# Two 64-column value products in place of one 128-column product, and one cast for a pair of heads

## The chip, the cores and the metric

The program runs on one core of one Trainium2 chip. The metric is the device time of one execution in microseconds (us). The engines are TensorE (PE; its weight loads are shown apart as PEld), VectorE (DVE), ScalarE (ACT), GpSimd (POOL) and SyncE (SP), which issues the transfers.

## The reference

Attention with a window and some global keys, then two feed-forward layers (the functions are cut to what is computed):

```python
def _attn_ref(q, k, v, n_global, n_local):         # q, k, v: batch 2, heads 8, sequence 768, head 64
    scores = scale * np.matmul(q, k.transpose(0, 1, 3, 2))
    keep = is_global | is_local                     # 8 global keys, the last 96 keys
    bias = -slopes[:, None, None] * dist[None, :, :]
    scores = np.where(keep, scores + bias, -1000000000.0)
    a = np.exp(scores - np.max(scores, axis=-1, keepdims=True))
    a = a / (np.sum(a, axis=-1, keepdims=True) + 1e-09)
    return np.matmul(a, v)

def reference(...):
    x = attn_out.transpose(0, 2, 1, 3).reshape(B * S, H * D)    # 1536 tokens x 512
    x = (s * relu(x @ w_in) ** 2 + b) @ w_out                   # w_in 512 x 2048, w_out 2048 x 512
    return relu(x @ moe2_w_in) ** 2 @ moe2_w_out
```

## The kernel before

**The work.** Everything that the feed-forward layers multiply is split in two: a rounded part (`hi`, type float32r) and the rest (`lo`), and a product is taken as hi·hi + lo·hi + hi·lo. The attention's transposes and value products are plain float32.

Attention goes by pairs of heads: 12 tiles of 128 tokens times 4 pairs are 48 pairs, numbered n. A pair's keys are 256 columns for each head (its own tile of 128 keys, and 128 that come before it), so its probabilities are 512 columns.

**The lead.** The first 16 pairs (`LED` = 16, four tiles) are done by themselves at the start. Pair 16 is begun in the lead too; from it on the "scaled" form below is used.

**Rounds with attention.** The first layer works on blocks of 512 tokens. A block is 16 steps, each with 128 of the 2048 inner columns. The 32 pairs 16 to 47 are woven into the 32 steps of the first two blocks: one pair in each step. The order on TensorE is written out by hand in `step` and is in a usual step s:

1. `score_products(n)`: 4 float32r matmuls of 256 columns into `ps_s` (lines 556 and 558);
2. `weigh_scaled(n - 1)`: the value product of the pair before, into `ps_b` (line 576);
3. `up`: 12 float32r matmuls of 512 columns into `ps_h` (lines 631, 639, 644);
4. `down_hi(s - 1)`: 8 such matmuls into `ps_y` (lines 659, 661);
5. `transpose_scaled(n)`: 4 float32 transposes of the scaled probabilities into `ps_b` (line 567);
6. `down_lo(s - 1)`: 4 matmuls (line 667).

At a change of block ("boundary") the order is scores, value product, down, and `up` with the transposes inside it. There is also the last pair's value product, without scores, at the start of the third block.

**What surrounds the value product.** ScalarE copies the transposed probabilities from `ps_b` to `probs_t` (line 935) and signals `pt_copied`, for which the value product waits. The transposed probabilities lie as four blocks of 128 columns, in the order (own keys, head 0), (own keys, head 1), (keys before, head 0), (keys before, head 1). A pair's values are stored as [64 columns of head 0, 64 columns of head 1] for each of the two key groups. The product's stationary operand is both heads' 128 value columns, the moving one both heads' 256 probability columns; so of each 128 x 256 result only two 64 x 128 blocks are used (`out_of_head`), and the other half pairs one head's values with the other's probabilities. It signals `pv_ready`.

ScalarE then makes the hi part of x (line 945) and VectorE the lo part (line 1205), in two instructions each, one for each head. The transposes of the next pair write the same bank `ps_b`, and wait for `xp_lo_done`. Loads of later values wait for `pv_ready` on SyncE's queue.

On ScalarE a step goes: wout_hi cast (line 999), x_hi (945), exponentials (915, 919), win_hi cast (909), relu (1023), square (1029), copy of the transposed probabilities (935). On VectorE: negated scores (1169), x_lo (1205), split of the next pair's q and k (1154, 1156), inverse sums (1195), scaling (1199), then g_hi, g_f32 and g_lo of the layer (1468, 1472, 1475). GpSimd makes k_lo, wout_lo and win_lo (lines 1611, 1629, 1623).

**After.** The third block and the whole second layer have no attention in them; the second layer uses other products (lines 856 to 858). The branch for other windows (`general_attention`) is not run with these inputs.

Of the kernel before, what the change touches and what calls it, by code (L numbers as in the profile page):

```python
# [7 lines left out]
ALU = mybir.AluOpType  # L8
# [6 lines left out]
P = 128  # L15
# [4 lines left out]
VB = 66  # L20
# [3 lines left out]
def block_mixed_stack(nc, B, H, S, D, F, qk_in, v_in, w_in, sb_in, n_in, ident_in, out):  # L24
# [12 lines left out]
    HP = H // 2  # L37
    NPAIRS = NT * HP
    STEPS = FC
    NG = STEPS // 4  # L40
# [16 lines left out]
    with ExitStack() as ctx:  # L57
        def sb(name, shape, dt=F32):
            return ctx.enter_context(nc.sbuf_tensor(name, shape, dt))
# [4 lines left out]
        def sem(name):  # L64
            return ctx.enter_context(nc.semaphore(name))
# [5 lines left out]
        def attention_sb(name, shape, dt=F32):  # L71
            return attention_scope.enter_context(nc.sbuf_tensor(name, shape, dt))
# [6 lines left out]
        x_hi = sb("x_hi", [P, KC * T], F32R)  # L79
        x_lo = sb("x_lo", [P, KC * T], F32R)  # L80
# [29 lines left out]
        probs_t = attention_sb("probs_t", [P, 2, 4 * P])  # L110
# [127 lines left out]
        xp_hi_done = sem("xp_hi_done")  # L238
        xp_lo_done = sem("xp_lo_done")
# [9 lines left out]
        def wait(eng, semaphore, count):  # L249

            if not (isinstance(count, int) and count <= 0):
                eng.wait_ge(semaphore, count)
# [5 lines left out]
        def tile_of(u, g):  # L258
            return LEAD + NG * u + g
# [60 lines left out]
        def layer_of(u):  # L320
            return 0 if isinstance(u, int) and u < L2 else 1

        def tokens_of(u):

            return ((u - layer_of(u) * L2) * CT, CT)
# [14 lines left out]
        def is_first(g):  # L340
            return isinstance(g, int) and g == 0

        def pair_work(u, g, j, attention):


            new = attention and u < L2 - 1 and not (u == 0 and is_first(g) and j == 0)
            pending = new or (attention and u == L2 - 1 and is_first(g) and j == 0)
            return new, pending, pending and is_first(g) and j == 0
# [10 lines left out]
        def scaled(n):  # L359
            return n - LED  # L360

        def x_of_head(x, tile, j, h):
            return xt_part(x, tile)[h * D:(h + 1) * D, j]

        def out_of_head(bank, h):
            return bank[h * D:(h + 1) * D, h * P:(h + 1) * P]

# [3 lines left out]
        def place(n):  # L373
            return n % PLACES
# [8 lines left out]
        def led_values(n):  # L383
            return values[:, place(n)]
# [7 lines left out]
        def x_part(x, k, tokens):  # L392

            return x[:, bass.ds(tokens[0] + k * T, tokens[1])]
# [5 lines left out]
        def xt_part(x, tile):  # L400

            return x[:].rearrange("p (k n) -> p k n", n=T)[:, :, bass.ds(tile * P, P)]
# [120 lines left out]
        def _(pe):  # L523
# [21 lines left out]
            def score_products(n, j, bank):  # L545

                pe.wait_ge(qk_hi_done, split(n))
                pe.wait_ge(q_lo_done, split(n))
                pe.wait_ge(k_lo_done, split(n))

                pe.wait_ge(probs_scaled, 2 * scaled(n))
                slot = j % 2
                for h in range(2):
                    o = blocks(bank, h)
                    q = qk_hi[:, slot, h * P:(h + 1) * P]
                    nc.tensor.matmul(o, q, window(qk_hi[:, slot], h), start=True, stop=False)
                    k = k_lo[:, slot].rearrange("p (s h n) -> p h s n", s=2, n=P)[:, h]
                    last = nc.tensor.matmul(o, q, k, start=False, stop=True)
                last.then_inc(scores_ready, 1)
# [11 lines left out]
            def weigh_scaled(n, j, bank, v):  # L571

                pe.wait_ge(pt_copied, n + 1)
                for seg in range(2):
                    first = 2 * seg * VB + VB - D
                    last = nc.tensor.matmul(bank[:, 0:2 * P], v[:, first:first + 2 * D],  # L576
                                            probs_t[:, j % 2, 2 * seg * P:(2 * seg + 2) * P],
                                            start=(seg == 0), stop=(seg == 1))
                last.then_inc(pv_ready, 1)

            def transpose_probs(n, j, bank, first_tile=False):
# [33 lines left out]
            def up(u, s, g, j, attention=0, between=lambda: None):  # L615

                tokens = tokens_of(u)

                wait(pe, relu_done, s - 1)
                opens = is_first(g) and j == 0 and layer_of(u) == 0  # L620
                if opens:

                    if attention:
                        pe.wait_ge(xp_hi_done, 2 * HP * NG * u)
                    else:
                        pe.wait_ge(xt_hi_done, (tokens[0] + tokens[1]) // P)

                pe.wait_ge(win_hi_done, s + 1)
                o = ps_h[:, j % 2, 0:tokens[1]]
                for k in range(KC):  # L630
                    nc.tensor.matmul(o, win_hi[:, j % 2, k * P:(k + 1) * P], x_part(x_hi, k, tokens),  # L631
                                     start=(k == 0), stop=False)
                if opens:
                    if attention:
                        pe.wait_ge(xp_lo_done, 2 * HP * NG * u)
                    else:
                        pe.wait_ge(xt_lo_done, (tokens[0] + tokens[1]) // P)
                for k in range(KC):
                    nc.tensor.matmul(o, win_hi[:, j % 2, k * P:(k + 1) * P], x_part(x_lo, k, tokens),  # L639
                                     start=False, stop=False)  # L640
                between()
                pe.wait_ge(win_lo_done, s + 1)
                for k in range(KC):
                    last = nc.tensor.matmul(o, win_lo[:, j % 2, k * P:(k + 1) * P], x_part(x_hi, k, tokens),  # L644
                                            start=False, stop=(k == KC - 1))
                last.then_inc(h_ready, 1)
# [141 lines left out]
            def step(u, g, j, attention):  # L788
                s = STEPS * u + 4 * g + j
                tile = tile_of(u, g)  # L790
                n = HP * tile + j
                first = is_first(g)

                begun = not (isinstance(s, int) and s == 0)
                before_j = (j - 1) % 4
                new, pending, boundary = pair_work(u, g, j, attention)
                if new:
                    score_products(n, j, ps_s)
                if pending:
                    if isinstance(n, int) and n - 1 == LED:  # L800
                        pe.wait_ge(led_v_loaded[place(LED)], 16 * (LED // PLACES + 1))
                        weigh_scaled(LED, before_j, ps_b, led_values(LED))
                    else:
                        pe.wait_ge(v_loaded[before_j], 16 * (tile - LEAD + (1 if j > 1 else 0)))
                        weigh_scaled(n - 1, before_j, ps_b, values[:, before_j])

                def turn():
                    if new:
                        pe.wait_ge(xp_lo_done, 2 * scaled(n))
                        transpose_scaled(n, j, ps_b)  # L810

                if boundary:


                    down_hi(s - 1, before_j, CT)
                    down_lo(s - 1, before_j, CT, True)
                    up(u, s, g, j, attention, turn)
                else:
                    if begun or not attention:
                        up(u, s, g, j)  # L820
                    if begun:
                        down_hi(s - 1, before_j, CT, bank_read_of(u) if first and j == 1 else None)
                    turn()
                    if begun:
                        down_lo(s - 1, before_j, CT, first and j == 0)
# [56 lines left out]
        def _(act):  # L882
# [58 lines left out]

            def split_pair_hi(n, tile, j, bank):
                act.wait_ge(pv_ready, n + 1)
                for h in range(2):
                    nc.scalar.copy(x_of_head(x_hi, tile, j, h), out_of_head(bank, h)).then_inc(xp_hi_done, 1)

            def lead():
                t_bank, s_bank = (ps_b, ps_y[:, 1]), (ps_s, ps_y[:, 0])
# [43 lines left out]
            def step(u, g, j, attention):  # L992
# [8 lines left out]
                if pending:  # L1001
                    split_pair_hi(n - 1, tile - 1 if j == 0 else tile, (j - 1) % HP, ps_b)
# [137 lines left out]
        def _(dve):  # L1140
# [59 lines left out]
                                            inverse[:, h:h + 1], None, ALU.mult).then_inc(probs_scaled, 1)  # L1200

            def split_pair_lo(n, tile, j, bank):
                for h in range(2):
                    dve.wait_ge(xp_hi_done, 2 * scaled(n) + h + 1)
                    nc.vector.tensor_tensor(x_of_head(x_lo, tile, j, h), out_of_head(bank, h),
                                            x_of_head(x_hi, tile, j, h), ALU.subtract).then_inc(xp_lo_done, 1)

            def split_xt_lo(tile, bank):
                dve.wait_ge(xt_hi_done, tile + 1)
# [519 lines left out]
```

## Time and profile before

| | |
|---|---|
| median of 3 runs | 620.37 us (620.28 to 620.55) |
| the profiled execution | 620.55 us, its span 618.5 us |
| granted TensorE clock, mean | 0.999 |
| PE busy | 609.0 us (98%) |
| DVE, ACT, POOL busy | 460.7 (74%), 395.1 (64%), 297.7 us (48%) |

The span is what the trace covers; 2.05 us of the execution lie around it. The ends of matmuls are modelled: a record's length is longer than the distance between the starts of two records, and it is this distance that a row of matmuls costs. A float32 matmul shows as two records, each with a weight load, a float32r matmul and a transpose as one.

### The profile page before, as it was taken

The page shows a single profiled execution, that of the slowest core. Times are in us where ns is not written, and L with a number is a line of the kernel's source. Part 1 is how long each engine was busy: PE and PEld are TensorE (multiplying, and loading weights), DVE is VectorE, ACT ScalarE, POOL GpSimd, SP SyncE. Part 2 cuts the span into 40 slices and gives each one's busy share as a digit, 9 for nine tenths or more (in the row PEclk, how much of TensorE's full clock was granted, in tenths as well). Part 3 has the DMA queues.
Part 4 walks back from the last instruction along what each step waited for, and adds up shares of the span by engine and source line. Part 5 has one row for each costly group of instructions (what it writes and reads, how often), then busy time and mean ns, then how long its engine had stood idle before and what let it go on. Part 6 is the DMA issues. An engine that isn't in the chain of part 4 may idle for free.

```text
span 618.5 us, 11567 instructions
## 1 busy us (share of the span) xinstructions
PE 609.0 (98%) x3357; PEld 526.1 (85%) x3357; DVE 460.7 (74%) x994; ACT 395.1 (64%) x826; POOL 297.7 (48%) x227
## 2 busy tenths in 40 slices
PE   8999999999999999999999999999999999999997
PEld 6887888888788888887888898989899998989895
DVE  8778888888888888854855667667886668866664
ACT  5767666666667666663454467666685656766663
POOL 7236665555556665534555425443435252434341
PEclk9999999999999999999999999999999999999999
DMA  7978453222223221013322310000010000100001
GB/s 172 224 217 271 153 147 102 68 68 77 64 76 89 74 68 44 1 35 107 100 82 94 102 36 2 0 0 1 2 69 1 0 1 2 69 1 0 0 0 68
DMA packets 20046, 41.51 MB, mean 67 GB/s; under 512 B 3040, under 2 KB 9312, under 8 KB 20000
## 3 DMA queue, kind: packets, MB, share of 16 engines
q1 hardware_dynamic: 19424, 40.75, 22.3%
q8 instruction: 22, 0.36, 0.2%
q10 hardware_dynamic: 576, 0.20, 0.1%
q14 instruction: 24, 0.20, 0.1%
HBM read 37.80 MB, written 3.15 MB: 66 GB/s over the span
## 4 chain that ended last, share of the span: by engine, by line
PE 91%; DVE 5%; issue 1%; ACT 1%; POOL 0%; DVEq 0%; ACTq 0%; POOLq 0%
PE ps_y L667 14%; PE ps_y L659 13%; PE ps_y L661 13%; PE ps_h L631 7%; PE ps_h L639 7%; PE ps_h L644 6%; PE ps_b L576 4%; PE ps_h L856 4%; PE ps_h L858 4%; PE ps_h L857 4%; PE ps_b L567 2%; PE ps_s L858 2%; PE ps_s L857 2%; PE ps_s L856 2%; PE ps_y L603 1%
## 5 line engine op out<-in xcount | busy, mean ns | idle before, releaser
L659 PE MATMUL ps_y<-g_hi,wout_hi 128*128 128x512 f32 x384 | 150.3, 391 | 0.1
L661 PE MATMUL ps_y<-g_hi,wout_lo 128*128 128x512 f32 x384 | 149.9, 390 | 0.0
L667 PE MATMUL ps_y<-g_lo,wout_hi 128*128 128x512 f32 x384 | 106.2, 398 | 0.9 <-DVE g_lo L1475 0.9
L1611 POOL TENSOR_TENSOR k_lo<-qk_raw,qk_hi 128x512 fp32r<-128x512 f32 x31 | 46.0, 1483 | 94.1 <-DVE qk_hi L1154 94.1
L1629 POOL TENSOR_TENSOR wout_lo<-w_raw,wout_hi 128x512 fp32r<-128x512 f32 x48 | 63.9, 1330 | 47.6 <-ACT wout_hi L999 47.6
L659 PEld LDWEIGHTS ps_y<-g_hi,wout_hi 128*128 128x128 f32 x384 | 72.2, 188 | 15.1 <-issue 0.7
L661 PEld LDWEIGHTS ps_y<-g_hi,wout_lo 128*128 128x128 f32 x384 | 72.2, 188 | 14.3
L667 PEld LDWEIGHTS ps_y<-g_lo,wout_hi 128*128 128x128 f32 x384 | 69.8, 188 | 14.1 <-DVE g_lo L1475 1.4
L1623 POOL TENSOR_TENSOR win_parts<-w_raw,win_parts 128x512 fp32r<-128x512 f32 x48 | 70.1, 1460 | 16.4 <-ACT win_parts L895 13.5
L1468 DVE TENSOR_SCALAR g_hi<-square,gate 128x512 fp32r<-128x512 f32 x48 | 32.4, 674 | 54.3 <-ACT square L1029 54.3
L1083 ACT ACTIVATE relu<-h_sums 128x512 f32<-128x512 f32 x48 | 30.4, 633 | 59.5 <-DVE h_sums L1507 57.3
L1667 POOL TENSOR_TENSOR wp_lo<-w_raw,win_parts 128x512 fp32r<-128x512 f32 (+1 forms) x24 | 24.9, 1038 | 74.0 <-ACT win_parts L1037 74.0
L1667 POOL TENSOR_TENSOR wp_lo<-w_raw,wp_hi 128x512 fp32r<-128x512 f32 (+1 forms) x24 | 24.4, 1019 | 70.8 <-ACT wp_hi L1037 70.8
L1507 DVE TENSOR_TENSOR h_sums<-ps_h,h_sums 128x512 f32<-128x512 f32 (+1 forms) x72 | 43.0, 598 | 19.5 <-PE ps_h L858 16.8
L631 PE MATMUL ps_h<-x_hi,win_parts 128*128 128x512 f32 x188 | 56.6, 423 | 0.0
L1472 DVE TENSOR_SCALAR g_f<-square,gate 128x512 f32<-128x512 f32 x48 | 55.2, 1150 | 0.0
L1504 DVE TENSOR_TENSOR g_lo<-square,g_hi 128x512 fp32r<-128x512 f32 x48 | 33.1, 689 | 27.7 <-ACT g_hi L1074 27.7
L999 ACT CAST wout_hi<-w_raw 128x512 fp32r<-128x512 f32 (+1 forms) x48 | 29.8, 621 | 34.5 <-PE ps_y L667 32.0
L639 PE MATMUL ps_h<-x_lo,win_parts 128*128 128x512 f32 x188 | 50.7, 391 | 0.0
L644 PE MATMUL ps_h<-x_hi,win_parts 128*128 128x512 f32 x188 | 50.4, 390 | 0.0
L1023 ACT ACTIVATE relu<-ps_h 128x512 f32<-128x512 f32 x48 | 28.8, 599 | 24.2 <-PE ps_h L644 22.4
L639 PEld LDWEIGHTS ps_h<-x_lo,win_parts 128*128 128x128 f32 x188 | 35.3, 188 | 7.9
(191 smaller groups left out, 1515.6 us busy)
## 6 DMA issues: line engine op xcount, KB each, us to landing
w_raw<-w_in SPq DMA_DIRECT2D x32, 512.0 KB, 4.0
qk_raw<-qk_in SPq DMA_DIRECT2D x67, 192.0 KB, 3.3
values<-v_in SPq DMA_DIRECT2D x40, 132.0 KB, 2.2
out<-staged SPq DMA_DIRECT2D x12, 256.0 KB, 2.3
w_raw<-qk_in SPq DMA_DIRECT2D x4, 192.0 KB, 5.1
qk_raw<-qk_in SPq DMA_DIRECT2D x4, 128.0 KB, 3.3
w_raw<-qk_in SPq DMA_DIRECT2D x4, 128.0 KB, 2.8
values<-v_in SPq DMA_DIRECT2D x6, 66.0 KB, 2.4
```

Of the source, the lines that this page charges most:

```text
L631: nc.tensor.matmul(o, win_hi[:, j % 2, k * P:(k + 1) * P], x_part(x_hi, k, tokens), start=(k == 0), stop=False)
L639: nc.tensor.matmul(o, win_hi[:, j % 2, k * P:(k + 1) * P], x_part(x_lo, k, tokens), start=False, stop=False)
L644: last = nc.tensor.matmul(o, win_lo[:, j % 2, k * P:(k + 1) * P], x_part(x_hi, k, tokens), start=False, stop=(k == KC - 1))
L659: nc.tensor.matmul(ps_y[:, k, 0:n], wout_hi[:, j % 2, k * P:(k + 1) * P], g, start=bank_read is not None, stop=False)
L661: nc.tensor.matmul(ps_y[:, k, 0:n], wout_lo[:, j % 2, k * P:(k + 1) * P], g, start=False, stop=False)
L667: nc.tensor.matmul(ps_y[:, k, 0:n], wout_hi[:, j % 2, k * P:(k + 1) * P], g_lo[:, j % 2, 0:n], start=False, stop=stop).then_inc(down_done, 1)
L1472: nc.vector.tensor_scalar(g_f32[:, 0:size], squares, s_gate, b_gate, ALU.mult, ALU.add).then_inc(g_f32_done, 1)
L1507: nc.vector.tensor_tensor(out, products, others, ALU.add).then_inc(combined, 1)
L1611: nc.gpsimd.tensor_tensor(k_lo[:, slot], qk_raw[:, j, QC:], qk_hi[:, slot, QC:], ALU.subtract).then_inc(k_lo_done, 1)
L1623: nc.gpsimd.tensor_tensor(win_lo[:, j % 2], raw[:, 0:CT], win_hi[:, j % 2], ALU.subtract).then_inc(win_lo_done, 1)
L1629: nc.gpsimd.tensor_tensor(wout_lo[:, j % 2], raw[:, CT:], wout_hi[:, j % 2], ALU.subtract).then_inc(wout_lo_done, 1)
L1667: nc.gpsimd.tensor_tensor(part(wp_lo[slot], first, last), source, part(wp_hi[slot], first, last), ALU.subtract).then_inc(wp_lo_done, 1)
```

## The change

The value product of a pair is issued as four matmuls, one for each key group and head. Each has 64 stationary columns (one head's values) and 128 moving columns (that head's probabilities), and writes 64 partitions of `ps_b`: head 0 partitions 0 to 63, head 1 partitions 64 to 127, both in columns 0 to 127. Since the pair's x columns now lie in one 128 x 128 block, `split_pair_hi` and `split_pair_lo` are one instruction each, with one signal instead of two, and the waits for these signals count one for each pair. The lead, the scores and the transposes are as before.

```diff
-        def x_of_head(x, tile, j, h):
-            return xt_part(x, tile)[h * D:(h + 1) * D, j]
-
         def out_of_head(bank, h):
-            return bank[h * D:(h + 1) * D, h * P:(h + 1) * P]
+            return bank[h * D:(h + 1) * D, 0:P]
...
                 for seg in range(2):
-                    first = 2 * seg * VB + VB - D
-                    last = nc.tensor.matmul(bank[:, 0:2 * P], v[:, first:first + 2 * D],
-                                            probs_t[:, j % 2, 2 * seg * P:(2 * seg + 2) * P],
-                                            start=(seg == 0), stop=(seg == 1))
+                    for h in range(2):
+                        first = 2 * seg * VB + VB - D + h * D
+                        last = nc.tensor.matmul(out_of_head(bank, h), v[:, first:first + D],
+                                                probs_t[:, j % 2, (2 * seg + h) * P:(2 * seg + h + 1) * P],
+                                                start=(seg == 0), stop=(seg == 1))
                 last.then_inc(pv_ready, 1)
...
-                        pe.wait_ge(xp_hi_done, 2 * HP * NG * u)
+                        pe.wait_ge(xp_hi_done, HP * NG * u)
...
-                        pe.wait_ge(xp_lo_done, 2 * HP * NG * u)
+                        pe.wait_ge(xp_lo_done, HP * NG * u)
...
-                        pe.wait_ge(xp_lo_done, 2 * scaled(n))
+                        pe.wait_ge(xp_lo_done, scaled(n))
...
                 act.wait_ge(pv_ready, n + 1)
-                for h in range(2):
-                    nc.scalar.copy(x_of_head(x_hi, tile, j, h), out_of_head(bank, h)).then_inc(xp_hi_done, 1)
+                nc.scalar.copy(xt_part(x_hi, tile)[:, j], bank[:, 0:P]).then_inc(xp_hi_done, 1)
...
-                for h in range(2):
-                    dve.wait_ge(xp_hi_done, 2 * scaled(n) + h + 1)
-                    nc.vector.tensor_tensor(x_of_head(x_lo, tile, j, h), out_of_head(bank, h),
-                                            x_of_head(x_hi, tile, j, h), ALU.subtract).then_inc(xp_lo_done, 1)
+                dve.wait_ge(xp_hi_done, scaled(n) + 1)
+                nc.vector.tensor_tensor(xt_part(x_lo, tile)[:, j], bank[:, 0:P], xt_part(x_hi, tile)[:, j],
+                                        ALU.subtract).then_inc(xp_lo_done, 1)
```

## Rows read from the trace of the kernel before

**Rows 1.** The page: span, busy time by engine, and the granted clock in 40 slices

```profile
span 618.5 us, 11567 instructions
PE 609.0 (98%) x3357; PEld 526.1 (85%) x3357; DVE 460.7 (74%) x994; ACT 395.1 (64%) x826; POOL 297.7 (48%) x227
PEclk9999999999999999999999999999999999999999
```

**Rows 2.** Busy by stretch: lead, rounds with attention, rest; a step with attention, one without

```profile
core 0: us, PE busy (x) PEld busy (x) DVE busy (x) ACT busy (x) POOL busy (x), PEclk, DMA share, GB/s
0.00:37.58 37.58, 35.36 (x239) 30.16 (x240) 30.51 (x150) 24.97 (x61) 18.14 (x30) 1.00 0.89 216
37.58:271.70 234.12, 232.26 (x1149) 194.55 (x1149) 193.29 (x448) 157.11 (x387) 131.80 (x96) 1.00 0.31 92
271.70:618.50 346.80, 341.37 (x1973) 301.35 (x1971) 236.86 (x397) 213.05 (x378) 147.72 (x102) 1.00 0.10 34
56.91:64.19 7.28, 7.28 (x39) 6.13 (x38) 6.47 (x15) 4.85 (x12) 4.39 (x4) 1.00 0.48 146
299.54:304.98 5.44, 5.44 (x26) 4.50 (x25) 5.41 (x6) 2.37 (x5) 2.99 (x3) 1.00 0.29 97
```

**Rows 3.** The chain that ended last, 77 to 86 us: start, us, what

```profile
77.38 0.44 PE ps_b L567 x4
77.82 0.92 PE ps_y L667 x4
78.74 0.12 PE ps_s L556
78.85 0.11 PE ps_s L558
78.97 0.12 PE ps_s L556
79.08 0.12 PE ps_s L558
79.20 0.86 PE ps_b L576 x4
80.06 0.93 PE ps_h L631 x4
80.99 0.92 PE ps_h L639 x4
81.91 0.91 PE ps_h L644 x4
```

**Rows 4.** Lines 576 and 539: lengths in ns (min/median/max), first and last start, form

```profile
L576 PEld LDWEIGHTS ps_b<-probs_t,values x128: 186/189/192, 41.7 to 269.4; 128*128 128x128 f32 x128
L576 PE MATMUL ps_b<-probs_t,values x128: 377/378/455, 41.8 to 269.6; 128*128 128x256 f32 x128
...
L539 PE MATMUL ps_y<-w_raw x8: 275/275/327, 11.2 to 14.4; 128*128 128x128 f32 x8
```

**Rows 5.** Timeline, other short matmuls and weight loads of the lead: start, length, xcount

```profile
13.98 0.66 PE L539 MATMUL ps_y<-w_raw 128*128 128x128 f32 x4
22.00 1.11 PE L603 MATMUL ps_y<-values,probs_t 128*128 128x66 f32 x8
22.00 0.97 PEld L603 LDWEIGHTS ps_y<-values,probs_t 128*128 128x128 f32 x8 [0.39 <-DVE x_rows L1188]
```

**Rows 6.** Groups of instructions from 37.58 to 271.70 us: busy, mean ns, idle before

```profile
L945 ACT CAST x_hi<-ps_b 64x128 f32 x40 | 10.4, 260 | 14.7 <-PE ps_b L576 14.2
L945 ACT CAST x_hi<-ps_b 64x128 fp32r<-64x128 f32 x24 | 6.2, 260 | 7.0 <-PE ps_b L576 6.7
L954 ACT CAST x_hi<-ps_y 128x128 fp32r<-128x128 f32 x1 | 0.3, 265 | 1.3 <-PE ps_y L706 1.3
L1205 DVE TENSOR_TENSOR x_lo<-ps_b,x_hi 64x128 f32 x40 | 11.5, 288 | 1.0
L1276 DVE TENSOR_TENSOR x_lo<-ps_y,x_hi 128x128 fp32r<-128x128 f32 x1 | 0.3, 292 | 0.0
```

**Rows 7.** Timeline of one step, all engines, in part: start, length

```profile
77.85 0.59 ACT L935 COPY probs_t<-ps_b 128x512 f32<-128x512 f32 x1 [0.85 <-PE ps_b L567]
79.04 1.03 PE L576 MATMUL ps_b<-probs_t,values 128*128 128x256 f32 x4
80.71 0.60 DVE L1205 TENSOR_TENSOR x_lo<-ps_b,x_hi 64x128 f32 x2
82.59 0.88 DVE L1199 TENSOR_SCALAR work<-ps_s,inverse 128x256 f32<-128x256 f32 x2
84.47 0.60 PE L567 MATMUL ps_b<-ident,work 128*128 128x128 f32 x4
```

**Rows 8.** Timeline, PE's waits in the first step with a value product and at the boundary

```profile
48.11 0.63 PE L567 MATMUL ps_b<-ident,work 128*128 128x128 f32 x4 [0.74 <-DVE work L1199]
159.01 1.02 PE L576 MATMUL ps_b<-probs_t,values 128*128 128x256 f32 x4
162.83 0.60 DVE L1205 TENSOR_TENSOR x_lo<-ps_b,x_hi 64x128 fp32r<-64x128 f32 x2
165.73 0.63 PE L567 MATMUL ps_b<-ident,work 128*128 128x128 f32 x4 [1.12 <-DVE work L1199]
```

## The prediction

> **What bounds the kernel now.** I read the page first: PE is busy 609.0 of 618.5 us, no other engine over 74%, and the granted clock stands in its top tenth in every slice [rows 1], so the 2.4 GHz level throughout. Then busy time by stretch: in the rounds with attention, the only ones that the change touches, PE is idle for 234.12 - 232.26 = 1.86 us, and a usual step with attention takes 7.28 us against 5.44 us without, with PE busy all of it and VectorE 6.47 us of the 7.28 [rows 2]. Then the chain that ended last, which in a usual step has only PE in it, one matmul group after the other; the value product is its 0.86 us piece [rows 3]. So in these steps what is taken from PE's row comes off the time one for one, until another engine becomes late; and what ACT and VectorE save is worth nothing there.
>
> **The value product.** It is 128 records for 64 matmuls in 32 pairs: 4 records a pair, each 256 moving columns [rows 4]. 0.86 / 4 = 0.215 us a record, that is 0.84 ns a column, or two 2.4 GHz clocks. In its place come 8 records of 128 columns with 64 stationary columns. A record's streaming should be half: 0.1075 us. If they follow one another, 8 x 0.1075 = 0.86 us: nothing is gained. The whole gain hangs on whether the matmul for partitions 0 to 63 and the one for 64 to 127 run at the same time in the two halves of the array. The trace of before has no such pair (every form of it has 128 columns of weights), so I bound it.
>
> With overlap and starts in the order of the program, head 0 and head 1 have two records each by turns (0, 0, 1, 1, 0, 0, 1, 1), and a record can only run beside one of the other half. The first runs alone, then three times two run together, and the last runs alone: 5 slots instead of 8, 5 x 0.1075 = 0.54 us, a gain of 0.32 us a pair. Perfect overlap would be 4 slots, 0.43 us, a gain of 0.43 us. On the other side, the nearest short float32 products, 128 columns against 128 stationary ones, start (0.66 - 0.275) / 3 = 0.128 us apart, with 0.275 us the length of one [rows 4, 5]. Eight of these would be 1.03 us: a loss of 0.17 us a pair. Weight loads of 128 columns start (0.97 - 0.19) / 7 = 0.111 us apart, with 0.19 us the length of one [rows 4, 5]; half the columns should be about half of it, 0.055 us, under the 0.1075 of a record, so they hide. I take the overlap in the order of the program, 0.32 us a pair: the two halves have no stationary cell, no partition of the bank and no moving column in common.
>
> By the Trainium skill, TensorE: Matmul & The Clock Gate, "Part 3: Packing small matmuls — row/col tiling", matmuls in different column tiles run at the same time, and three tiles of 32 columns measured 2.38 times the speed of one after the other; no row of this trace shows two tiles at once. By that ratio over three, 0.79 of each slot, the estimate would be a gain near the 0.32 us above.
>
> **Going into and out of the narrow form.** Each pair goes from 128-column products (scores) to 64-column ones and back to 128 (`up`). What such a change costs no row shows. The nearest changes of form that are there, from float32 to float32r, cost 0.93 - 0.91 = 0.02 us (first group of `up` behind the value product, against the last group) [rows 3]. The other bound is an array that has to run empty and can't load ahead: a record lasts 0.378 us with 0.215 between starts [rows 4], so 0.163 us of it is the way through and out, and a first record that wasn't loaded ahead is 0.03 us longer (0.63 against 0.60 us for the same four transposes, behind a wait and in a row) [rows 7, 8]: 0.19 us. With the whole weight load of 0.189 us [rows 4] exposed too it is 0.35 us. Two changes a pair: 0.04, 0.38 or 0.70 us. I take 0.03 us for a change, 0.06 a pair, close to the row that is nearest in kind.
>
> **Which pairs collect it.** Of the 32 pairs, two are followed by a wait of PE for the scaled probabilities: 0.74 us in the first step and 1.12 us at the boundary [rows 8]. There PE just waits longer, and what counts is that VectorE has one instruction less. So 30 pairs x (0.32 - 0.06) = 7.8 us.
>
> **The casts.** ACT's two of 0.260 us become one of 128 x 128, which elsewhere takes 0.265 us; VectorE's two of 0.288 us (0.60 us as a pair) become one of 0.292 us [rows 6, 7]. That takes 0.26 us from ACT and 0.31 us from VectorE in each step. In 30 steps it lies beside PE's row and brings nothing; in the two steps where PE waits for VectorE, 2 x 0.31 = 0.6 us. One signal less of each kind has no queue behind it. Sum: 7.8 + 0.6 = 8.4 us.
>
> **What is late next.** PE's step becomes 7.28 - 0.26 = 7.02 us; VectorE has 6.47 - 0.31 = 6.16 us in it and isn't full. The closest due time on PE is that of the transposes: VectorE ends the scaling at 82.59 + 0.88 = 83.47 us and the transposes start at 84.47 [rows 7], 1.00 us of room. PE reaches them 0.26 us earlier, VectorE has 0.31 us less ahead of them, so the room stays. The value product itself waits for the copy of the transposed probabilities, done at 77.85 + 0.59 = 78.44 us, and runs on the chain from 79.20: 0.76 us of room [rows 3, 7], and the piece between them is not touched. The lo part is done at 81.31 us, 3.2 us ahead of the transposes that overwrite the bank [rows 7]. Loads wait for `pv_ready` on SyncE's queue; they come 0.3 us sooner, at a DMA share of 0.48 in such a step [rows 2].
>
> The profiled execution took 620.55 us; 620.55 - 8.4 = 612.15. It lies 0.18 us over the median of the runs, so 612.0 us is what I predict for the median after.
>
> **The rivals.**
>
> *Overlap, but each change of form costs as much as the overlap gives (ends on the other side).* Place: the two ends of each value product. It decides from 0.16 us a change on, half of the 0.32 gained. At 0.19 us: 30 x (0.32 - 0.38) = -1.8, with the casts' 0.6: 1.2 us slower, 621.6. At 0.35 us: 30 x 0.38 = 11.4 less 0.6: 631. For it: PE's row has no gap at all where loads are made ahead, so there is something to lose. Against: the changes of form that are shown cost 0.02 us. By the Trainium skill, TensorEngine Tiling (Array Packing), "Key Properties", changing the tiling mode drains the TensorE; in this kernel it would be this rival. Chance 0.25, between 613.5 and 625: half of that on the slower side.
>
> *No overlap, cheap changes.* The 8 records follow one another. With 0.86 us for them and 0.04 for changes: 30 x 0.04 = 1.2 less 0.6: 621. With the 1.03 us of the lead's spacing: 30 x 0.21 = 6.3 less 0.6: 626. For it: PE's records start in a strict row everywhere in this trace. Chance 0.17.
>
> *No overlap and an array run empty at each end.* 30 x 0.38 less 0.6: 10.8 us slower, 631; up to 30 x (0.17 + 0.70) = 26 us slower. Chance 0.13.
>
> *The change doesn't do what it says on the chip:* weights of 64 columns are handled as a full-width form. Then it is the second rival.
>
> *My forecast*, overlap with cheap changes: 0.45. Its own range is from 607 us (perfect overlap, changes at 0.01: 30 x 0.42 + 0.6 = 13.2 us) to 614 (0.1 us a pair for the changes: 30 x 0.22 + 0.6 = 7.2 us, rounded up).
>
> **The numbers.** No change within 0.2% means within 1.24 us, about what a measurement of this kernel can tell. Faster: 0.45 and 0.07 of the first rival, 0.52. Same: 0.06 of the first rival and 0.03 of the second, 0.09. Slower: 0.39. The range that leaves out the dear tail (over 627: the third rival and the end of the first) and the near-perfect overlap (under 609) is 609 to 627.
>
> **What would show each step.** The value product as 256 records with 64 columns of weights. In the chain its piece of 0.54 us, against 0.86 in a row without overlap or over 1 us with empty ends; starts of two records of different heads at the same time. The first group of `up` still 0.93 us, and the first 64-column record close behind the last score product: a gap of 0.15 us or more at either is the first rival. A usual step of 7.0 us. L945 and L1205 once a pair, about 265 and 292 ns. The two waits of PE for VectorE's scaling [rows 8] stay within 0.1 us of what they are, and appear in no other step. I would be wrong above all if the halves don't run together, or if the array is emptied between forms.

## The result and the profile after

The changed kernel takes 617.18 us (median of 4 runs, 617.09 to 617.30) against 620.33 us before (620.28 to 620.55): a ratio of 0.9948, 95% interval 0.9934 to 0.9963. It is 3.15 us faster; 8.4 us were forecast, to 612.0 us. The page of the changed kernel, the lines that answer to [rows 1]:

```profile
span 615.5 us, 11684 instructions
PE 605.9 (98%) x3485; PEld 516.6 (84%) x3485; DVE 437.7 (71%) x962; ACT 385.4 (63%) x794; POOL 293.0 (48%) x227
```

Busy time by stretch, a usual step with attention and one without, for [rows 2]. The step with attention went from 7.28 to 7.19 us, PE still busy all of it, the one without stayed:

```profile
56.90:64.09 7.19, 7.19 (x42) 5.84 (x41) 5.88 (x15) 4.42 (x12) 4.32 (x4) 1.00 0.55 149
299.54:304.98 5.44, 5.44 (x26) 4.50 (x25) 3.97 (x5) 2.37 (x5) 3.07 (x2) 1.00 0.29 98
```

The chain that ended last, for [rows 3] (columns: start, us, what). Lines have moved up: 567 is now 564, 667 is 666, 556 and 558 are 553 and 555, 576 is 575, 631, 639 and 644 are 630, 638 and 643:

```profile
76.83 0.44 PE ps_b L564 x4
77.27 0.94 PE ps_y L666 x4
78.21 0.11 PE ps_s L553
78.32 0.12 PE ps_s L555
78.44 0.12 PE ps_s L553
78.56 0.11 PE ps_s L555
78.67 0.59 PE ps_b L575 x8
79.26 1.12 PE ps_h L630 x4
80.38 0.92 PE ps_h L638 x4
```

Read the two groups side by side. The value product's piece fell from 0.86 to 0.59 us, a gain of 0.27 us. The first group of `up` behind it rose from 0.93 to 1.12 us, while the groups after it are as before. Net 0.08 us for a step.

The value product's line, for [rows 4], with the line of the first group of `up` (lengths in ns, min/median/max), and the value product's records in the timeline of the same step (three views that begin later and later, so that finished records drop out; columns: start, length, line, xcount counting the records still running):

```profile
L575 PE MATMUL ps_b<-probs_t,values x256: 272/273/323, 41.9 to 266.6; 128*64 128x128 f32 x128
...
L630 PE MATMUL ps_h<-x_hi,win_parts x188: 387/389/499, 42.5 to 350.5; 128*128 128x512 f32 x188
```

```profile
78.39 0.28 PE L555 MATMUL ps_s<-k_lo,qk_hi 128*128 128x256 f32 x1
78.60 0.66 PE L575 MATMUL ps_b<-probs_t,values 128*64 128x128 f32 x8
...
78.76 0.50 PE L575 MATMUL ps_b<-probs_t,values 128*64 128x128 f32 x6
...
78.87 0.39 PE L575 MATMUL ps_b<-probs_t,values 128*64 128x128 f32 x4
...
78.98 0.28 PE L575 MATMUL ps_b<-probs_t,values 128*64 128x128 f32 x2
...
79.19 0.76 PEld L630 LDWEIGHTS ps_h<-x_hi,win_parts 128*128 128x128 f32 x4 [0.17 <-issue]
79.19 1.19 PE L630 MATMUL ps_h<-x_hi,win_parts 128*128 128x512 f32 x4
```

The eight records start two by two: at 78.60, 78.76, 78.87 and 78.98 us. So the two halves of the array run together, and perfectly: four slots (a slot is the time from one start to the next in one half) of 0.11 us. Around them are two gaps. The last score product starts at 78.39 and usually takes 0.115 us to the next start; instead it is 0.21, and the first slot lasts 0.16 instead of 0.11: 0.15 us on the way in. Behind the last slot the first group of `up` is 1.12 - 0.92 = 0.20 us longer, and its first weight load starts only at 79.19, 0.21 us behind the last value record, where a record usually has its load made under the one ahead: 0.20 us on the way out.

The records split both gaps once more. On the way in, 0.21 - 0.115, about 0.09 us, pass before the first value record starts, and this record is 0.05 us longer than the others (323 against 273 ns). On the way out, 0.21 - 0.11, 0.10 us, pass before the first record of `up` starts, and this one is 0.11 us longer (499 against 389 ns). The first part is alike at both ends. The second is about the spacing of weight loads from [rows 4, 5], 0.111 us for 128 columns and by estimate 0.055 us for 64: on the way in 64 columns have to be loaded first, on the way out 128.

Casts, for [rows 6]: one operation each in place of two, at the forecast durations:

```profile
L943 ACT CAST x_hi<-ps_b x32: 258/267/300, 43.2 to 266.9; 128x128 f32 x20, 128x128 fp32r<-128x128 f32 x12
L1202 DVE TENSOR_TENSOR x_lo<-ps_b,x_hi x32: 284/291/293, 45.2 to 267.2; 128x128 f32 x20, 128x128 fp32r<-128x128 f32 x12
```

PE's two waits for VectorE, for [rows 8], and the last transposes (timeline of the changed kernel):

```profile
47.91 0.63 PE L564 MATMUL ps_b<-ident,work 128*128 128x128 f32 x4 [0.63 <-DVE work L1197]
...
164.09 0.63 PE L564 MATMUL ps_b<-ident,work 128*128 128x128 f32 x4 [1.02 <-DVE work L1197]
...
264.72 0.60 PE L564 MATMUL ps_b<-ident,work 128*128 128x128 f32 x4
```

The same last transposes in the kernel before:

```profile
267.55 0.60 PE L567 MATMUL ps_b<-ident,work 128*128 128x128 f32 x4
```

These add the whole difference up. The first transposes come 48.11 - 47.91 = 0.20 us sooner. From there to the last ones it is 219.44 us before and 216.81 after, 2.63 less: 0.20 in the step with the second wait and 2.43 in the 29 others, 0.084 each. Behind the last transposes another 0.17. Together 3.00 us, the difference of the spans. The 0.084 us of a step is the net of the two groups above, 0.27 less 0.19.

### The profile page after: what moved, and what is told of

Its sections match the earlier page's. It is cut to its first block, busy times and chain, and to the rows that moved or that the text cites. A ratio compares the mean times of both kernels' runs of the same rounds, so it can differ in the third digit from the quotient of the medians.

```text
span 615.5 us, 11684 instructions
## 1 busy us (share of the span) xinstructions
PE 605.9 (98%) x3485; PEld 516.6 (84%) x3485; DVE 437.7 (71%) x962; ACT 385.4 (63%) x794; POOL 293.0 (48%) x227
## 3 DMA queue, kind: packets, MB, share of 16 engines
HBM read 37.80 MB, written 3.15 MB: 67 GB/s over the span
## 4 chain that ended last, share of the span: by engine, by line
PE 91%; DVE 5%; ACT 1%; issue 1%; POOL 0%; DVEq 0%; ACTq 0%; POOLq 0%
PE ps_y L666 14%; PE ps_y L658 13%; PE ps_y L660 13%; PE ps_h L630 7%; PE ps_h L638 7%; PE ps_h L643 6%; PE ps_h L855 4%; PE ps_h L857 4%; PE ps_h L856 4%; PE ps_b L575 3%; PE ps_b L564 2%; PE ps_s L857 2%; PE ps_s L856 2%; PE ps_s L855 2%; PE ps_y L602 1%
## 5 line engine op out<-in xcount | busy, mean ns | idle before, releaser
L1465 DVE TENSOR_SCALAR g_hi<-square,gate 128x512 fp32r<-128x512 f32 x48 | 46.0, 959 | 72.8 <-ACT square L1027 72.8
L1620 POOL TENSOR_TENSOR win_parts<-w_raw,win_parts 128x512 fp32r<-128x512 f32 x48 | 65.5, 1365 | 15.7 <-ACT win_parts L894 13.5
L630 PE MATMUL ps_h<-x_hi,win_parts 128*128 128x512 f32 x188 | 53.9, 408 | 0.0
L643 PE MATMUL ps_h<-x_hi,win_parts 128*128 128x512 f32 x188 | 50.4, 390 | 0.0
L934 ACT COPY probs_t<-ps_b 128x512 f32<-128x512 f32 (+1 forms) x40 | 22.6, 565 | 31.5 <-PE ps_b L564 30.1
```

The source lines that it names most:

```text
L1465: nc.vector.tensor_scalar(g_hi[:, j % 2, 0:size], squares, s_gate, b_gate, ALU.mult, ALU.add).then_inc(g_hi_done, 1)
L1620: nc.gpsimd.tensor_tensor(win_lo[:, j % 2], raw[:, 0:CT], win_hi[:, j % 2], ALU.subtract).then_inc(win_lo_done, 1)
```

## The experiments

The question after the result: the overlap is there and larger than forecast, and something takes 0.35 of the 0.43 us back. Theory A: a visit to the 64-column form costs a fixed price, because the array runs empty on the way in and out. Theory B: the sequencer can't issue so many short instructions as fast as they run, so the gap follows their number. Each run is compared with the kernel before on the same chip (620.46 us median for e1 to e4, 620.30 for e5 to e8). The granted clock is 0.999 or 1.000 in every run, so it explains none of the differences.

### e1: two pairs a visit

Half the visits, the same products (`visit` issues those of pairs n - 2 and n - 1):

```diff
-                if pending:
-                    ...
-                        weigh_scaled(n - 1, before_j, ps_b, values[:, before_j])
+                if pending and j % 2 == 0:
+                    visit(tile, j, isinstance(n, int) and n - 2 == LED)
...
+                nc.scalar.copy(xt_part(x_hi, tile)[:, j:j + 2], bank[:, 0:2 * P].rearrange("p (k n) -> p k n", n=P)
+                               ).then_inc(xp_hi_done, 1)
```

> The changed kernel, but the value products of two pairs are issued together in every second step (16 visits to the 64-column form instead of 32), and their casts are one operation for both. Nothing is left out. Theory A (each visit to the narrow form costs a fixed 0.35 us, 0.14 on the way in and 0.20 on the way out, because the array runs empty): 15 visits less that count, 15 x 0.35 = 5.2 us, so about 612 us; the block of 16 records lasts 8 x 0.11 and has the same two gaps as before. Theory B (the gaps are the sequencer, which cannot issue 8 short weight loads and 8 short matmuls as fast as they run): the gap grows with the number of records in a burst, twice as long and half as often, so 617 us, no change.

Measured 613.35 us (ratio 0.9885, interval 0.9869 to 0.9902). Chain of e1, a step with a visit and one without:

```profile
78.01 1.02 PE ps_b L575 x16
79.04 1.14 PE ps_h L643 x4
80.18 0.92 PE ps_h L651 x4
...
85.68 0.92 PE ps_h L643 x4
```

16 records take 1.02 us, 8 took 0.59: the difference is four more slots of 0.1075, and 1.02 - 8 x 0.1075 = 0.16 us is the gap on the way in, as with 8 records. The way out is 1.14 - 0.92 = 0.22 us, and nothing in the step without a visit. The gap doesn't grow with the number of records: B falls. It is 1.3 us slower than I expected, because I had miscounted. In the changed kernel 2 of the 32 pairs are covered by PE's two waits for VectorE; with this order the visits fall into other steps, and in e1's trace these two waits are 1.41 and 1.81 us where the changed kernel has 0.63 and 1.02, 0.8 us more each. So all 16 visits count, and the two pairs' streaming with them: 14 x 0.35 - 2 x 0.43 = 4.0 us, against 3.83 measured between the medians of the two runs (3.96 if each is taken from the kernel before beside it).

### e2: two visits for each pair

The last argument of `weigh_half` is the key group, 0 for the own keys and 1 for the keys before:

```diff
+                    weigh_half(n - 1, before_j, ps_b, v, 0)
                 if new:
                     score_products(n, j, ps_s)
                 if pending:
...
-                        weigh_scaled(n - 1, before_j, ps_b, values[:, before_j])
+                    weigh_half(n - 1, before_j, ps_b, v, 1)
```

> The changed kernel, but the two key groups' value products of a pair are issued apart, one ahead of the score products and one behind them: two visits to the narrow form in a step and the same instructions. Nothing is left out. Theory A: 30 visits more that count, 30 x 0.35 = 10.5 us, about 628 us. Theory B: half as many records in a burst, so each gap is about half and the sum stays: about 617 us.

Measured 627.88 us (ratio 1.0119, 1.0103 to 1.0136), 10.7 us over the changed kernel; A said 10.5. Timeline of e2:

```profile
72.06 0.44 PE L572 MATMUL ps_b<-probs_t,values 128*64 128x128 f32 x4
72.43 0.38 PE L553 MATMUL ps_s<-qk_hi 128*128 128x256 f32 x1
```

A burst of only 4 records has its gaps too: 0.37 us from the first value record to the first score product, of which two slots of streaming are 0.215.

### e3 and e4: both heads in one half of the array; head by head

e3, with the order of e4 (the x of odd heads is not computed):

```diff
         def out_of_head(bank, h):
-            return bank[h * D:(h + 1) * D, 0:P]
+            return bank[0:D, h * P:(h + 1) * P]
```

> The changed kernel, head by head, with both heads' products written to partitions 0 to 63, so both use the same 64 columns of the array; the x of the odd heads is then not what the reference wants. To be held against e4, which has the same order. If the halves of the array ran at the same time in the changed kernel, 8 slots of 0.1075 us follow one another here: 4 x 0.1075 = 0.43 us a pair more. Theory A (fixed gaps): 30 x 0.43 = 12.9 us more, about 630 us. Theory B (issue): the longer row hides the issue, the gaps of 0.35 us vanish: 30 x 0.08 = 2.4 us more, about 619.5 us. If the overlap was only apparent in the records: no change.

e4:

```diff
-                for seg in range(2):
-                    for h in range(2):
+                for h in range(2):
+                    for seg in range(2):
```

> The changed kernel with the four matmuls of a pair in the order head 0, head 0, head 1, head 1. Nothing is left out. If each half of the array takes its next matmul by itself, however far behind in the program it stands: still 4 slots, 617 us. If only neighbours in the program can run together, as the prediction had it: 7 slots instead of 4, 3 x 0.1075 x 30 = 9.7 us more, 627 us.

Measured: e3 630.32 us (ratio 1.0159, 1.0142 to 1.0175), e4 617.52 us (0.9952, 0.9935 to 0.9968). The pieces of the value product and of the group behind it, first in e3's chain, then in e4's:

```profile
72.95 1.02 PE ps_b L575 x8
73.97 1.12 PE ps_h L630 x4
```

```profile
71.51 0.59 PE ps_b L575 x8
72.10 1.12 PE ps_h L630 x4
```

e3 against e4 is 12.8 us, 30 x 0.43 = 12.9: with the same instructions in one half, 8 slots follow one another, so the overlap is real, and worth 0.43 us a pair. The two gaps are unchanged although the row is twice as long (1.02 - 8 x 0.1075 = 0.16, and 1.12 less the usual 0.92 of such a group = 0.20): B falls again. And e4 shows that the order in the program doesn't matter here: four records of head 0 ahead of four of head 1 still take 0.59 us, and the first two records start 0.01 us apart.

### e6 and e7: the price of a visit without any value product in it

The kernel before, its 128-column value product kept, with one small product of zeros ahead of it (e6 with M = 64, e7 with M = 128):

```diff
                 pe.wait_ge(pt_copied, n + 1)
+                nc.tensor.matmul(bank[0:M, 2 * P:2 * P + 32], zeros[:, 0:M], zeros[:, 0:32], start=True, stop=True)
                 for seg in range(2):
```

> The kernel before, with its 128-column value product, and ahead of it one small bfloat16 product of zeros with 64 stationary and 32 moving columns into columns of the bank that nobody reads. It measures the price of a visit by itself, without any value product in the narrow form. Theory A: 30 x (0.35 + about 0.05 for the product itself) = 12 us, about 632 us. Theory B (many short instructions are needed for a gap): about 622 us, as e7.

> The control of e6: the same small product with 128 stationary columns, no change of form. Both theories: 30 x 0.05 to 0.1 us = 1.5 to 3 us, about 622 to 623.5 us. If it costs as much as e6, the price in e6 is that of any short product at this place, not of the form.

Measured: e6 629.99 us (ratio 1.0156, 1.0141 to 1.0172), e7 623.82 us (1.0058, 1.0042 to 1.0073). That is 9.7 and 3.5 us over the kernel before; over 30 steps 0.32 and 0.12 us for one small product. Timelines, e6 then e7:

```profile
65.05 0.28 PE L558 MATMUL ps_s<-k_lo,qk_hi 128*128 128x256 f32 x1
65.25 0.20 PE L574 MATMUL ps_b<-zeros 128*64 128x32 bf16 x1
65.39 1.13 PE L577 MATMUL ps_b<-probs_t,values 128*128 128x256 f32 x4
```

```profile
64.44 0.28 PE L558 MATMUL ps_s<-k_lo,qk_hi 128*128 128x256 f32 x1
64.56 0.19 PE L574 MATMUL ps_b<-zeros 128*128 128x32 bf16 x1
64.60 1.11 PE L577 MATMUL ps_b<-probs_t,values 128*128 128x256 f32 x4
```

One product of 32 columns in the narrow form is enough: it starts 0.20 us behind the last score product where the wide one starts 0.12 behind, and the next product starts 0.14 us behind it instead of 0.04. The price of a visit by itself lies between 0.20 us (e6 less e7) and 0.32 us (e6 as a whole, with the small product in it; e7's 0.12 us is the price of a short product at this place). That is under the 0.35 us of the visits with value products, but most of it, and B, which had both alike, is out. Both came 2 us and 0.3 us off what I had written; I had put the product's own cost at 0.05 to 0.1.

### e8: casts by head

```diff
-                nc.scalar.copy(xt_part(x_hi, tile)[:, j], bank[:, 0:P]).then_inc(xp_hi_done, 1)
+                for h in range(2):
+                    rows = slice(h * D, (h + 1) * D)
+                    copied = nc.scalar.copy(xt_part(x_hi, tile)[rows, j], bank[rows, 0:P])
+                copied.then_inc(xp_hi_done, 1)
```

and the same on VectorE.

> The changed kernel, with the casts of x again one operation for each head (two on ScalarE, two on VectorE, 64 partitions each). Nothing is left out. It isolates the term of the casts. By the prediction it counts only in the two steps where PE waits for VectorE: 2 x 0.3 = 0.6 us more, 617.8 us. Rival: some of the gain of the 30 other steps comes from the casts too: then over 618.5 us. If VectorE's second operation isn't ahead of what PE waits for: 617.2 us.

Measured 617.66 us (ratio 0.9957, 0.9943 to 0.9970), 0.48 us over the changed kernel, where the runs of one kernel spread by 0.2 to 0.3. The first wait, in its timeline, is 0.82 us against 0.63:

```profile
48.09 0.63 PE L564 MATMUL ps_b<-ident,work 128*128 128x128 f32 x4 [0.82 <-DVE work L1200]
```

Those transposes start 0.18 us later than in the changed kernel. The second wait is 1.20 us against 1.02, and the last transposes start at 265.05 us, 0.33 later; so the steps without a wait add nothing. The casts are worth something only at the two waits, about 0.2 us each and not 0.3: of 3.15 us they are 0.3 by the trace and 0.5 by the medians.

### e5: four pairs a visit

As e1, with 8 visits; one cast for a tile. Two more places for transposed probabilities lie in the half of the value buffer that only the lead uses, and SyncE loads a tile's values one tile later, behind the visit that frees them:

```diff
+        def turned(j):
+            return probs_t[:, j] if j < 2 else flat(values[:], HP * VC + (j - 2) * 4 * P, 4 * P)
...
-            pending = new or (attention and u == L2 - 1 and is_first(g) and j == 0)
+            pending = attention and j == 0 and not (u == 0 and is_first(g))
...
+                for j in range(4):
+                    load_values(HP * tile + (j - HP), j, False)
                 for j in range(4):
                     load_pair(HP * tile + j, j, False)
```

> As e1, but the value products of a whole tile, four pairs, are issued together at the start of the next tile: 8 visits to the 64-column form, the casts one operation for a tile, values loaded one tile later, two of the four places for transposed probabilities in the part of the value buffer that only the lead uses. Nothing is left out. Theory A (a fixed 0.35 us for each visit): in e1 all 16 visits counted, so 8 fewer are 8 x 0.35 = 2.8 us less than e1's 613.35, about 610.5 us. Theory B (the gap follows the number of records, already worn by e1 to e3): 613 us. Rival: ScalarE and VectorE get a tile's casts at once and the loads come later, so the transposes or the loads become late and eat it: above 612 us.

Measured 611.94 us (ratio 0.9865, 0.9850 to 0.9880): 1.4 us under e1 (1.25 if each is taken from the kernel before beside it), not 2.8. Chain of e5 first, then its timeline in the last step of a tile:

```profile
62.88 1.90 PE ps_b L584 x32
64.78 1.14 PE ps_h L649 x4
```

```profile
110.49 1.64 DVE L1484 TENSOR_SCALAR g_hi<-square,gate 128x512 fp32r<-128x512 f32 x1 [0.75 <-ACT square L1046]
110.55 1.30 POOL L1639 TENSOR_TENSOR win_parts<-w_raw,win_parts 128x512 fp32r<-128x512 f32 x1
...
115.60 0.88 DVE L1216 TENSOR_SCALAR work<-ps_s,inverse 128x256 f32<-128x256 f32 x2
...
116.03 0.39 PE L679 MATMUL ps_y<-g_hi,wout_lo 128*128 128x512 f32 x1
116.53 0.66 PE L575 MATMUL ps_b<-ident,work 128*128 128x128 f32 x4
```

32 records take 1.90 us, again 16 slots and 0.16 to 0.18 of gap, so each visit saved gives what A says. What is missing went into a new wait: steps without a visit are 6.4 us, and VectorE, after g_hi from 110.49 on, ends the scaling at 116.48 and only then can the transposes start, 0.50 us behind the last matmul where 0.23 is usual. It is so in the last step of four tiles, about 0.27 us each, 1.1 of the 1.4 us that are missing; four other steps have 0.05 to 0.08 us each. That is the rival written down for e5, transposes that become late, but the trace shows something in it that the rival did not name: g_hi, from which VectorE's row of work leads to the scaling, takes 1.64 us here and 0.55 in other steps, as in the one at 88.60 us. A subtraction of GpSimd runs meanwhile, from 110.55 to 111.85, and g_hi ends 0.28 us behind it. No run takes this meeting away; 1.1 us less ahead of the scaling would, by estimate, more than cover the 0.27. e5 is the fastest version here: 8.4 us under the kernel before, 5.2 under the changed one (611.94 against 617.18, each from its own runs).

## Why the prediction was right or wrong, step by step

- **What bounds the kernel: right.** A usual step has only PE in its chain, before and after, and what left PE's row came off the time one for one.
- **The halves run together: right, and under-sized.** I took 5 slots, 0.32 us a pair, because I let only neighbours in the program run side by side. It is 4 slots, 0.43 us, in the changed kernel and also with the heads one behind the other (e4). That was my upper bound.
- **Going into and out of the narrow form: the step that failed.** I took 0.03 us a change, 0.06 a pair, "close to the row that is nearest in kind", the change from float32 to float32r. It measured 0.15 us in and 0.20 out, 0.35 a pair, in e1, e2, e3 and e5 at any number of records, and 0.20 to 0.32 with a single small product (e6, e7). The other bound I had worked out, an array that has to run empty and load anew at 0.19 us a change, was the right size: 0.38 a pair. The row I preferred is a change of number format, in which the loads are still made ahead; the trace of before had nothing like a change of width, and nearness in kind was no reason to go to the low end.
- **The net of a pair:** 0.43 - 0.35 = 0.08 instead of 0.32 - 0.06 = 0.26 us. Times 30 that is 2.4 (2.5 in the trace) instead of 7.8 us. Two errors worked against each other: the changes took 30 x 0.29 = 8.7 us more than forecast, the overlap gave 30 x 0.11 = 3.3 us more. That the total is no further off is luck.
- **The casts:** forecast at 0.265 and 0.292 us and measured so, hidden in the 30 steps as said. At the two waits 0.3 to 0.5 us in all instead of 0.6.
- **What is late next: right** for this change; no step got a new wait, and the two old ones went from 0.74 and 1.12 to 0.63 and 1.02 us. In e5, with shorter steps, VectorE is late.
- **The first rival** (overlap, but dear changes) is the one that happened, in my numbers at 613.5 to 625, with 621.6 for changes at 0.19 us. Its sign, a gap of 0.15 us or more, is there at both ends. It did not reach the other side, since perfect overlap moves its point of decision from 0.16 to 0.215 us a change, and 0.175 is below that. "Changing tiling mode (not just tile) drains the TensorE" (the Trainium skill, TensorEngine Tiling (Array Packing), "Key Properties"): the traces agree, with 0.15 us in and 0.20 us out. In the prediction I set it beside a chance of 0.25; a rule that names the very operation, together with a bound of the size that it implies, should have had the most weight.
- What stays open: how much of the 0.35 us is the weight load that isn't made ahead and how much the array running empty. The split of the records above gives an estimate, 0.05 + 0.11 = 0.16 us for the two loads and 0.09 + 0.10 = 0.19 us for running empty, and by it the way out costs more because twice as many columns of weights are loaded. No run varies the load alone, so this is a reading and not shown.

## What to carry to other kernels

Two 64-column float32 products in the two halves of the array do run at the same time, but each excursion from 128-column work and back costs a fixed 0.35 us here, so count excursions, not products: one pair's 0.43 us barely pays for it, two pairs' 0.86 us does. When no row shows an operation, price it by the bound that follows from its mechanism (here the tail of a record and a load not made ahead), not by a row that only looks alike. And when a covered step is moved, count anew which ones are covered: e1 missed by just that.

## What the runs showed of the hardware beyond this

- Which matmuls run together isn't decided by neighbourhood in the program: with four records of one half ahead of four of the other (e4) both halves still start together, and the visit takes 0.59 us where one half alone takes 1.02 (e3).
- In the changed kernel VectorE's busy time fell by 23 us, while the casts explain 9 (32 x 0.29). Most of the rest is a shift in how it meets GpSimd: in sum g_f (`g_f32` in the code) fell from 55.2 to 31.7 us, while g_hi rose from 32.4 to 46.0. The same g_f operation in the same place of a step, in the changed kernel, then before:

```profile
76.22 1.27 POOL L1620 TENSOR_TENSOR win_parts<-w_raw,win_parts 128x512 fp32r<-128x512 f32 x1
...
77.70 0.53 DVE L1469 TENSOR_SCALAR g_f<-square,gate 128x512 f32<-128x512 f32 x1
```

```profile
77.61 1.48 POOL L1623 TENSOR_TENSOR win_parts<-w_raw,win_parts 128x512 fp32r<-128x512 f32 x1
...
77.86 1.52 DVE L1472 TENSOR_SCALAR g_f<-square,gate 128x512 f32<-128x512 f32 x1
```

  It takes 0.53 us by itself and 1.52 us when it starts while GpSimd's subtraction runs, and then ends 0.29 us behind it (79.38 against 79.09 us). In the changed kernel it costs nothing, since VectorE isn't on the chain; in e5 it is. The Trainium skill, SBUF — State Buffer, "Who interferes with whom", has VectorE's two-port modes and GpSimd share a port pair as an exclusive lock, which whoever comes first holds for the whole instruction. These rows agree with the lock; in which mode the operation was they don't show.
